# Hash-masked attention: the bits of the hash as twelve rows of the score product

### What does this kernel compute?

```python
def _attn_ref(q, k, v, proj):                     # (2, 8, 768, 64) each, proj (64, 6)
    B, H, S, D = q.shape
    q_bits = (np.einsum('bhsd,dk->bhsk', q, proj) > 0).astype(np.int64)
    k_bits = (np.einsum('bhsd,dk->bhsk', k, proj) > 0).astype(np.int64)
    powers = 2 ** np.arange(6)
    q_bucket = np.sum(q_bits * powers, axis=-1)
    k_bucket = np.sum(k_bits * powers, axis=-1)
    mask = q_bucket[:, :, :, None] == k_bucket[:, :, None, :]
    scores = np.matmul(q, k.transpose(0, 1, 3, 2)) / np.sqrt(D)
    scores = np.where(mask, scores, -1000000000.0)
    attn = np.exp(scores - np.max(scores, axis=-1, keepdims=True))
    attn = attn / (np.sum(attn, axis=-1, keepdims=True) + 1e-09)
    return np.matmul(attn, v)

def _moe_ref(x, w_in, w_out, s, b):               # x (1536, 512), w_in (512, 2048)
    r = np.maximum(x @ w_in, 0.0)
    return (s * (r * r) + b) @ w_out

def _moe2_ref(x, w_in, w_out):
    h = x @ w_in
    return (h * np.clip(h + 3.0, 0.0, 6.0) / 6.0) @ w_out
# the output: attention, its heads side by side as x, then _moe_ref, then _moe2_ref
```

### Which lines change?

The hash now gives bits directly. `hash_products` multiplies with the projection in both signs, VectorE compares each row with zero and puts a weight on it (`hash_bits`), and twelve rows of these, instead of 64, stand in `x_qk`; every bit that differs lowers a score by 2^33. The sign pass, the pattern table with its making, and the `match` product go. The two halves of a head's hash stand at t == 5 of one head and t == 0 of the next, between the reads of `out_acc`.

A query with no like key no longer comes out right by itself. The tiles of turned probabilities have two more columns per block (130 instead of 128) with ones, so that the value product also yields the sum of the values. GpSimd sets flags from the row maximum, a query without like key gets a factor of 0 on its row and 1/768 on the sum of the values (`flags`, `inverses`, `mean_of_values`, `add_mean`), and both sets of factors travel through DRAM. ScalarE reads the first half of `out_acc`, VectorE the second. The DMA queue fetches the raw rows first in each head, the parts are placed before the halves of a head are brought together, and the first block of the network waits for four pairs of heads, not seven. Renamings, plain reshaping of `x_high` and `x_low`, and the setting of constants are cut below.

```diff
-UNLIKE = 2.0 ** 60
+MASKED = 1e9
+PENALTY = 2.0 ** 33
 TINY = 1.1754944e-38
-ZR = 2 * BITS
+KROW = 32
+ZR = KROW + 2 * BITS
+XR = HD + 2 * BITS
+
+
+BW = P + 2
+OW = QT * BW
...
-        pt_hi = sb("pt_hi", [P, QT * QT, P], F32R)
-        pt_lo = sb("pt_lo", [P, QT * QT, P], F32R)
...
-            def place_buckets(h):
-                x, placed = x_qk[h % 2], buckets_placed[h % 2]
-                sp.wait_ge(buckets_done, 2 * h + 2)
-                sp.dma_start(words(x[HD:P, 0]), words(buckets[0:HD])).then_inc(placed, 16)
-                sp.dma_start(words(x[HD:P, 1]), words(buckets[HD:P])).then_inc(placed, 16)
+            def place_bits(h):
+                x, placed, rows = x_qk[h % 2], bits_placed[h % 2], slice(HD, XR)
+                sp.wait_ge(bits_done, 2 * h + 2)
+                sp.dma_start(words(x[rows, 0]), words(bits[0:2 * BITS])).then_inc(placed, 16)
+                sp.dma_start(words(x[rows, 1]), words(bits[KROW:ZR])).then_inc(placed, 16)
 
             def spread_inverses(h):
                 sp.wait_ge(inv_done, h + 1)
-                sp.dma_start(inv_dram[h].rearrange("(p t) -> p t", t=QT), inv[:, h * QT:(h + 1) * QT]
-                             ).then_inc(inv_stored, 16)
+                sp.dma_start(inv_dram[h].rearrange("w (p t) -> p w t", t=QT), inv[:, h]).then_inc(inv_stored, 16)
                 sp.wait_ge(inv_stored, h * 16 + 16)
                 if h >= 2:
-                    sp.wait_ge(norm_done, h // 2)
-                sp.dma_start(inv_rows[own(h)], inv_dram[h].partition_broadcast(HD)).then_inc(inv_placed, 16)
+                    sp.wait_ge(mean_done, h // 2)
+                sp.dma_start(inv_rows[own(h)].rearrange("p w n -> p (w n)"),
+                             inv_dram[h].rearrange("w n -> (w n)").partition_broadcast(HD)).then_inc(inv_placed, 16)
...
             def bring_together(h):
-                sp.wait_ge(out_read, 2 * h + 2)
+                sp.wait_ge(c0_read, h + 1)
+                sp.wait_ge(c1_read, h + 1)
                 pair = h // 2
                 if h % 2 == 0:
                     if pair:
-                        sp.wait_ge(sum_done, pair)
+                        sp.wait_ge(whole_done, pair)
...
             for h in range(NH):
-                if h >= 2:
-                    bring_together(h - 2)
-                if h + 1 < NH:
-                    place(h + 1)
-                    place_buckets(h + 1)
-                if h >= 1:
-                    spread_inverses(h - 1)
                 if h + 3 < NH:
                     load_raw(h + 3)
                 if h + 1 < NH:
                     load_v(h + 1)
+                    place(h + 1)
+                if h >= 2:
+                    bring_together(h - 2)
+                if h + 1 < NH:
+                    place_bits(h + 1)
+                if h >= 1:
+                    spread_inverses(h - 1)
...
+            def flags(h):
+                at = slice(h * QT, (h + 1) * QT)
+                pool.wait_ge(max_done, (h + 1) * QT)
+                g.tensor_scalar(alike[:, at], neg_max[:, at], MASKED, 1.0, ALU.is_lt, ALU.mult
+                                ).then_inc(alike_done, 1)
+                g.tensor_scalar(inv[:, h, 1], neg_max[:, at], MASKED, 1.0 / SEQ, ALU.is_ge, ALU.mult
+                                ).then_inc(flags_done, 1)
+                pool.wait_ge(exp_done, (h + 1) * QT)
+                g.tensor_scalar(denom[:, at], den[:, at], 1e-9, 1.0, ALU.add, ALU.mult).then_inc(denom_done, 1)
+
+            def inverses(h):
+                at = slice(h * QT, (h + 1) * QT)
+                pool.wait_ge(raw_inv_done, h + 1)
+                pool.wait_ge(alike_done, h + 1)
+                g.tensor_tensor(inv[:, h, 0], raw_inv[:, at], alike[:, at], ALU.mult).then_inc(inv_done, 1)
+
             def normalise(pair):
                 pool.wait_ge(sum_done, pair + 1)
                 pool.wait_ge(inv_placed, pair * 32 + 32)
-                both = even[pair % 2][:].rearrange("r (t p) -> r t p", t=QT)
-                g.tensor_tensor(both, both, inv_rows[:].rearrange("r (p t) -> r t p", t=QT), ALU.mult
-                                ).then_inc(norm_done, 1)
+                sums = even[pair % 2][:].rearrange("r (t p) -> r t p", p=BW)[:, :, 0:P]
+                rows = inv_rows[:].rearrange("r w (p t) -> r w t p", t=QT)
+                g.tensor_tensor(sums, sums, rows[:, 0], ALU.mult).then_inc(norm_done, 1)
+
+            def mean_of_values(pair):
+                to = rest[:].rearrange("r (t p) -> r t p", p=BW)[:, :, 0:P]
+                rows = inv_rows[:].rearrange("r w (p t) -> r w t p", t=QT)
+                g.tensor_scalar(to, rows[:, 1], even[pair % 2][:, P:P + 1], 1.0, ALU.mult, ALU.mult
+                                ).then_inc(mean_done, 1)
+
+            def add_mean(pair):
+                pool.wait_ge(norm_done, pair + 1)
+                pool.wait_ge(mean_done, pair + 1)
+                sums = even[pair % 2][:].rearrange("r (t p) -> r t p", p=BW)[:, :, 0:P]
...
@@ -355,31 +395,44 @@
                 h, t = divmod(i, QT)
                 if t == 0 and h and h + 2 < NH:
                     scale_queries(h + 2)
-                if t == 1 and h % 2 == 0 and h >= 4:
+                if t == 0 and h % 2 == 0 and h >= 4:
+                    add_mean((h - 4) // 2)
+                if t == 1 and h:
+                    flags(h - 1)
+                    inverses(h - 1)
+                if t == 2 and h % 2 == 0 and h >= 4:
                     x_low((h - 4) // 2)
                 if t == 3 and h + 2 < NH:
                     split_low(h + 2)
                 if t == 3 and h % 2 and h >= 3:
                     add_rest((h - 3) // 2)
-                if t == 4 and h % 2 and h >= 3:
-                    normalise((h - 3) // 2)
                 if t == 4:
                     values_low(h)
-                if i == NU - 5:
+                if t == 5 and h % 2 and h >= 3:
+                    normalise((h - 3) // 2)
+                    mean_of_values((h - 3) // 2)
+                if i == NU - 4:
                     wi_low(0)
-                if i == NU - 3:
+                if i == NU - 2:
                     wo_low(0)
+            add_mean(NH // 2 - 2)
             wi_low(1)
+            flags(NH - 1)
+            inverses(NH - 1)
+            wo_low(1)
             x_low(NH // 2 - 2)
-            wo_low(1)
             wi_low(2)
             wo_low(2)
+            wi_low(3)
             add_rest(NH // 2 - 1)
             normalise(NH // 2 - 1)
-            wi_low(3)
+            mean_of_values(NH // 2 - 1)
             wo_low(3)
+            add_mean(NH // 2 - 1)
+            wi_low(4)
+            wo_low(4)
             x_low(NH // 2 - 1)
-            for u in range(4, NUNIT):
+            for u in range(5, NUNIT):
                 wi_low(u)
                 wo_low(u)
...
-            def hash_signs(h, c):
-                act.wait_ge(z_ready, 2 * h + c + 1)
-                if h:
-                    act.wait_ge(match_ready, 2 * (h - 1) + c + 1)
-                sc.activation(signs[:, c * HALF:(c + 1) * HALF], out_acc[0:ZR], ACT.Sign, bias=minus_tiny[0:ZR]
-                              ).then_inc(signs_done, 1)
...
+            def read_first_half(h):
+                act.wait_ge(pv_ready, 2 * h + 1)
+                if h % 2 == 0 and h >= 4:
+                    act.wait_ge(x_lo_done, h // 2 - 1)
+                if h % 2 and h >= 3:
+                    act.wait_ge(rest_odd, (h // 2) * 16)
+                    act.wait_ge(odd_moved, (h // 2) * 16)
+                sc.activation(home(h)[:, 0:OW // 2], out_acc[:, 0:OW // 2], ACT.Copy).then_inc(c0_read, 1)
...
-            for i in range(NU + LAG + 1):
+            for i in range(NU + QT):
                 h, t = divmod(i, QT)
-                if i in (2, 3):
-                    hash_signs(1, i - 2)
-                if t == 5 and h + 2 < NH:
-                    hash_signs(h + 2, 0)
-                if t == 0 and h and h + 1 < NH:
-                    hash_signs(h + 1, 1)
+                if t == 3 and h:
+                    read_first_half(h - 1)
...
-                if t == 0 and h % 2 == 0 and 4 <= h:
+                if t == 1 and h % 2 == 0 and 4 <= h <= NH:
                     x_high((h - 4) // 2)
...
-                if u == 2:
+                if u == 3:
                     x_high(NH // 2 - 1)
...
-            def match_buckets(h, c):
-                dve.wait_ge(match_ready, 2 * h + c + 1)
+            def hash_bits(h, c):
+                dve.wait_ge(z_ready, 2 * h + c + 1)
                 if h:
-                    dve.wait_ge(buckets_placed[(h - 1) % 2], ((h - 1) // 2 + 1) * 32)
-                vec.tensor_scalar(buckets[:, c * HALF:(c + 1) * HALF], out_acc, threshold[:], weight[:], ALU.is_gt,
-                                  ALU.mult).then_inc(buckets_done, 1)
+                    dve.wait_ge(bits_placed[(h - 1) % 2], ((h - 1) // 2 + 1) * 32)
```

(93 more changed lines are left out.)

### What does the profiler show before the change?

How to read it: one execution, slowest core, us unless ns; L and a number is a source line. 1 busy time by engine, 2 the same in 40 slices (tenths; PEclk the granted TensorE clock), 3 DMA queues, 4 the chain that set the end, 5 groups by cost and what they waited for, 6 DMA issues and landing times.

```text
span 853.7 us, 10839 instructions
## 1 busy us (share of the span) xinstructions
PE 788.9 (92%) x3777; PEld 654.1 (77%) x3777; DVE 376.1 (44%) x574; ACT 445.1 (52%) x811; POOL 352.8 (41%) x275
## 2 busy tenths in 40 slices
PE   1789888989889968999999999999999999999998
PEld 0578777878778856888888888888888888888886
DVE  3488777868778832222422242223222322232222
ACT  1567677767767723444544454445444444444443
POOL 3211543415434426444444444444444444444442
PEclk9899999999999988999999999999999999999999
DMA  4645548565585313333333233333333433343321
GB/s 122 173 122 148 125 126 206 130 166 123 131 220 150 110 38 102 99 99 99 90 95 90 96 99 99 99 92 93 91 94 99 148 99 97 91 138 95 98 88 50
DMA packets 50230, 96.72 MB, mean 113 GB/s; under 512 B 9216, under 2 KB 11264, under 8 KB 50176
## 3 DMA queue, kind: packets, MB, share of 16 engines
q1 hardware_dynamic: 50176, 96.03, 41.0%
HBM read 62.92 MB, written 3.19 MB: 77 GB/s over the span
## 4 chain that ended last, share of the span: by engine, by line
PE 74%; issue 6%; DVE 5%; DMA 4%; ACT 4%; SPq 4%; POOL 3%; ACTq 0%; POOLq 0%; DVEq 0%
PE ring L735 31%; PE ring L759 8%; PE trans L759 7%; PE ring L757 7%; PE trans L757 7%; PE out_acc L718 4%; DMA y_qk<-lo 3%; PE trans L702 3%; PE ring L690 2%; DVE pt_lo L539 2%; PE ring L691 2%; ACT pt_hi L418 1%; ACT probs L410 1%; PE out_acc L670 1%; DVE neg_max L527 1%
## 5 line engine op out<-in xcount | busy, mean ns | idle before, releaser
L332 POOL TENSOR_TENSOR wo_lo<-w_raw,wo_hi 128x512 fp32r<-128x512 f32 x96 | 124.2, 1294 | 292.8 <-ACT wo_hi L440 292.8
L735 PE MATMUL ring<-x_hi,wi_hi 128*128 128x512 f32 x384 | 152.8, 398 | 6.1 <-POOL x_lo L322 3.4
L735 PE MATMUL ring<-x_lo,wi_hi 128*128 128x512 f32 x384 | 152.8, 398 | 0.0
L735 PE MATMUL ring<-x_hi,wi_lo 128*128 128x512 f32 x384 | 152.5, 397 | 0.0
L447 ACT ACTIVATE act_raw<-ring 128x512 f32<-128x512 f32 x96 | 57.3, 597 | 156.4 <-PE ring L735 156.4
L327 POOL TENSOR_TENSOR wi_lo<-w_raw,wi_hi 128x512 fp32r<-128x512 f32 x96 | 124.5, 1297 | 10.8 <-ACT wi_hi L434 10.8
L410 ACT ACTIVATE probs<-ring,neg_max 128x768 f32<-128x768 f32 x96 | 86.2, 898 | 59.9 <-DVE neg_max L527 59.9
L527 DVE TENSOR_REDUCE neg_max<-ring 128x1 f32<-128x768 f32 x96 | 91.3, 951 | 56.7 <-PE ring L691 56.7
L621 DVE SCALAR_TENSOR_TENSOR act_raw<-act_raw,ring 128x512 f32<-128x512 f32 x48 | 33.0, 687 | 160.5 <-ACT act_raw L447 160.5
L618 DVE SCALAR_TENSOR_TENSOR act_raw<-act_raw,s_col 128x512 f32<-128x512 f32 x48 | 38.2, 796 | 147.6 <-ACT act_raw L447 147.6
L539 DVE TENSOR_TENSOR pt_lo<-trans,pt_hi 128x512 fp32r<-128x512 f32 x144 | 93.9, 680 | 6.2 <-ACT pt_hi L418 5.9
(11 more groups left out here) (91 smaller groups left out, 1362.1 us busy)
## 6 DMA issues: line engine op xcount, KB each, us to landing
w_raw<-in_w_in SPq DMA_DIRECT2D x96, 256.0 KB, 2.8
w_raw<-in_w_out SPq DMA_DIRECT2D x96, 256.0 KB, 2.5
raw<-in_qk SPq DMA_DIRECT2D x16, 384.0 KB, 4.0
x_qk<-hi SPq DMA_DIRECT2D x32, 192.0 KB, 4.5
y_qk<-hi SPq DMA_DIRECT2D x32, 192.0 KB, 5.0
y_qk<-lo SPq DMA_DIRECT2D x32, 192.0 KB, 5.1
x_qk<-buckets SPq DMA_DIRECT2D x32, 192.0 KB, 4.0
v_raw<-in_v SPq DMA_DIRECT2D x16, 192.0 KB, 4.2
```

Of the source, the lines that this page charges most:

```text
L332: g.tensor_tensor(wo_lo[u % 2][:], w_raw[:, (2 * u + 1) % RW], words(wo_hi[u % 2][:]), ALU.subtract).then_inc(wo_lo_done, 1)
L735: m = mm(hid[u % 2], a[u % 2][:, w], c[:, x], start=n == 0, stop=n == 3 * KT - 1)
```

### How fast was the old version?

| | value |
|---|---|
| median of 3 runs | 853.47 us (851.26 to 859.34) |
| the profiled execution, time | 855.66 us |
| the profiled execution, span | 853.7 us |
| PE busy | 788.9 us, 92% |
| DVE busy | 376.1 us, 44% |
| ACT busy | 445.1 us, 52% |
| POOL busy | 352.8 us, 41% |

### What was expected?

TensorE was busiest in the attention, with VectorE and ScalarE bounding the rest after the change: 14.2 + 11.0 + 3.1 + 3.4 + 2.5 - 2.0 = 32 us, three quarters counted, 24 us; forecast 829 us, 8 in 10 between 814 and 845.

### What happened to the run time?

Run time went up by 1.6%.

The changed kernel takes 869.36 us (median of 4 runs, 866.70 to 870.22), against 854.46 us for the kernel before (median of 4 runs, 851.26 to 859.34): 1.016 times as long (95% interval 1.011 to 1.022), so it is slower. 829 us were forecast, in a range up to 845.

The account below looks back on a forecast made before the run.

Parts of the forecast that it names:

- the match product and its waits go: In the attention's hash: dropping the match product saves 14.2 us of TensorE waits and 11.0 us of its 26 products.
- The start: Before the heads: two match products, two sign passes and a chain of tiny VectorE steps go, about 2 to 3 us.
- 14.2 us: In the attention: the match product's waits, 9.0 us for the signs and 5.2 us for the buckets, go.
- half of 6.2: In the attention: half of the hash product's 6.2 us wait for the reader of the odd heads goes.
- The discount for VectorE: In the attention: VectorE and ScalarE lose only about 1 us a head and bound the rest; three quarters counted, 24 us.
- ScalarE takes one of the two reads: In the attention: ScalarE takes one of VectorE's reads, which with moved hash halves saves half of 6.2 us.
- GpSimd has room: GpSimd fits the mean and its addition, each near 2.27 us; additions may hold weight splits 1 to 3 us at the turn.
- The rival that the prediction named: In the heads: GpSimd, awaiting VectorE's reciprocals, delivers keys late, stalling TensorE about 2 us a head; about 865 us; slower: 0.07.
- a gain of 3.4 us: At the turn to the network: waiting only for the first batch's x saves up to 3.4 us.
- a loss of 1 to 3 us: At the turn to the network: GpSimd's additions may hold weight splits by 1 to 3 us.

### Why was the prediction wrong?

**The main cause.** The change is slower because one DMA queue, which issues in order, waits until GpSimd has made the mean of the values, a pass that the change adds, before it sends the next head's parts (the high and low parts of its queries and keys), and because the first read of `out_acc`, which TensorE waits for, now stands behind a split on ScalarE that needs those parts to be placed. Two small edits show the size. With the factors (`inv_rows`) spread one head later in the queue, so that its waits are long met, the changed kernel took 824.1 us instead of 869.4; with both reads on VectorE as well, 806.7 us. The two faults cost 62.7 us together. The held-up queue costs 45.2 us, or 38.2 with both reads on VectorE; the read on ScalarE costs 24.5 us, or 17.5 with the queue mended. The ledger, by medians: the old kernel (854.5 us) without its own, smaller block took 848.5 to 848.7 us, the new hash takes 41.8 us off that (40 by the ratios to the old kernel run beside each), and the two faults add 62.7 us: 869.4 us.

**That the match product and its waits go was right, and sized too low.** The prediction's sum was 32 us, counted as 24 because VectorE and ScalarE would bound the rest. With the queue not held up and both reads on VectorE, in the old kernel (848.5 us) and the new one (806.7), the hash gave 41.8 us, even with its mean, whose removal gave 3.3. Of the difference in span of 43.3 us (848.7 against 805.4), 5.6 us come at the start (first score product at 15.4 us instead of 21.0), 35.9 us in the heads and 1.8 us behind them. The start was forecast at 2 to 3 us. For the waits the sum had 14.2 us and half of 6.2; 23.0 us of them were there to go, among them 4.2 for VectorE's read of the even heads, which the sum left out. The clock was not in it either: 1.00 against 0.97 between 60 and 240 us. The discount for VectorE was wrong: in that stretch VectorE is busy for 159.8 of 180 us, but TensorE for 177.0.

**That ScalarE takes one of the two reads was booked as a small gain and was a cost.** The prediction asked how much work each engine has, not what stands ahead of the read in its order. It stands behind a copy of probabilities and the split of the next head. With the queue mended it cost 17.5 us, about 1 us a head; with the queue blocked 24.5 us (869.4 to 844.9), since it then waits for a late split.

**The step that failed outright: what a longer row on GpSimd triggers.** The prediction said that GpSimd has room and put its new passes at 1 to 3 us at the turn to the network, and at nothing in the heads. It did not follow who waits for their end. The issue of `inv_rows` waits for the mean, since it reuses the tile. In the pair of heads that was followed the queue started nothing for 9.3 us, until 0.06 us after the mean had ended, and TensorE then stood for 6.8 us. Leaving the mean out of the changed kernel gave 18.6 us; with the queue and the reads mended it gave 3.3 us: the same passes, a price several times as high. The old kernel had a wait of the same kind, for its normalising pass, and lost 5.7 us by it: the queue went on 6.9 us after the start of ScalarE's split. In the changed kernel it is 9.5 us, of which the mean is 1.7 and an operation put ahead of the normalising 1.0, and the heads, 15.5 us instead of 16.5, leave less time to hide it. What the placing of the normalising and the shorter heads cost in time was not tried, so why the block costs 38 to 45 us now and 5.7 before is shown only in part.

On the wait itself the Trainium skill says, on its page "DMA: Bandwidth & Descriptors", section "Anatomy of one DMA — SWDGE (gpsimd) path", as a general note, that DMA engines do not wait on semaphores and that any such wait happens on the issuing sequencer before dispatch. The trace agrees: the next issue of the queue came 9.3 us after the one before, as soon as the mean had ended, and everything behind it came later with it.

**The rival that the prediction named was near in time and wrong in cause.** It said that GpSimd, waiting for VectorE's reciprocals, would deliver keys late, about 2 us a head, and put that at 865 us (16 heads of 2 us on top of 829 would be 861). GpSimd does stand there, for 7.2 us in the pair that was followed, but its split began only when ScalarE's high part was there. With the queue mended, moving the wait behind the split changed nothing: 824.1 us both times. That the measured 869.4 us lie near its figure is luck.

**The clock adds to each stall.** In the stall that was followed TensorE was idle for 6.8 us, then worked for 5.5 us at 0.50 of its clock, 2.7 us lost. There are five such stalls, 34.0 us of idle time. In the 6 to 7 us behind each the granted clock was 0.55 to 0.73 on average, which loses 12 us in all, an estimate from busy time and clock. Together that is 46 us, close to the 45.2 us that the mended queue gave back. The Trainium skill's page "TensorE: Matmul & The Clock Gate", Part 1, says the same of an array that was idle, that its clock passes at half rate.

**Fetching raw rows first was right to leave out of the sum for the old kernel, and not for the new.** The old kernel with the new order took 848.5 us, with the old one 848.7 (both with the factors spread later). The new kernel with the old order took 31.7 us more with the other faults mended and 20.9 us more as it was. The move of an even head waits for the additions, which now end later, and ahead of the parts it is a second block of the same kind.

**At the turn to the network** the forecast of a gain of 3.4 us and a loss of 1 to 3 us was near: the wait for `x_lo` (3.4 us) went, and waits for `wi_lo` grew from 2.7 to 6.3 us. Mending the turn alone (weights and first hidden block ahead of the last reads) gave 6.0 us.

### What carries over to other kernels?

When work is added to an engine that has room, list who waits for its end, and what stands behind those waits in the same in-order queue: a DMA queue that waits on a reused tile holds up every transfer behind it. Put waits that can be met late behind transfers that are needed early; here one index (h - 2 instead of h - 1) was worth 45.2 us, and with all the mends together, the turn to the network among them, the kernel took 799.6 us, 6.4% less than the old one. When a read moves to another engine, look at what it will stand behind there, not only at how busy that engine is.

### What did the runs show of the hardware?

A score product on 76 contraction rows takes the time of one on 128: mean 361 against 356 ns over all 192 (at different granted clocks), at least 335 against 333 ns. The fewer rows bring nothing on TensorE itself; the gain is in the passes and waits ahead of it. 390 columns in blocks of 130 took at least 337 ns against 333 for 384, 1.2% more.
